# Attention head loop: order of reciprocals, masks and exponentials, and transposes of a 64-row block at 64 columns

**Trace summary.** The page is one execution under the profiler, slowest core; times in us unless marked ns, Lnnn a source line. Parts: engine busy times, 40 slices in busy tenths (PEclk is TensorE's granted clock), DMA queues, the critical chain, the costliest instruction groups (busy, mean ns, idle before and its releaser), DMA issues.

```text
span 1080.8 us, 16584 instructions
## 1 busy us (share of the span) xinstructions
PE 1055.4 (98%) x5718; PEld 928.9 (86%) x5718; DVE 579.5 (54%) x1192; ACT 530.1 (49%) x1174; POOL 399.2 (37%) x615
## 2 busy tenths in 40 slices
PE   7999999999999999999999999998998999999998
PEld 6988888888887878888899888998998988888887
DVE  6788777777653643323232244777778764332323
ACT  5777787787772222222222133667666662222222
POOL 4789888777751511000010134544354331000000
PEclk9999999999999999999999999999999999999999
DMA  5777789778743634223130301342333464434423
GB/s 124 180 211 214 159 227 225 198 213 210 201 124 123 211 88 146 69 79 96 49 98 2 117 20 40 98 170 94 132 132 108 148 222 147 137 105 128 136 79 117
DMA packets 148195, 145.36 MB, mean 134 GB/s; under 512 B 66640, under 2 KB 102992, under 8 KB 148112
## 3 DMA queue, kind: packets, MB, share of 16 engines
q1 hardware_dynamic: 147056, 144.04, 46.3%
q10 hardware_dynamic: 1056, 0.26, 0.1%
HBM read 97.00 MB, written 47.26 MB: 133 GB/s over the span
## 4 chain that ended last, share of the span: by engine, by line
PE 82%; DVE 6%; POOL 4%; ACT 3%; issue 2%; DMA 2%; SPq 1%; ACTq 0%; DVEq 0%; POOLq 0%
PE ps L1581 18%; PE ps L1441 16%; PE ps L1443 16%; PE ps L1442 16%; PE ps L1436 4%; PE ps L1417 4%; PE ps L1401 2%; PE ps L1402 2%; DVE wgo L1138 2%; PE ps L1379 2%; PE ps L1454 1%; POOL probs L734 1%; DMA stage<-in_moe_w_out_dram 1%; DVE late_acts L1243 1%; DVE wv L1138 1%
## 5 line engine op out<-in xcount | busy, mean ns | idle before, releaser
L1581 PE MATMUL ps<-wgo,hid 128*128 128x512 f32 x594 | 140.8, 393 | 1.9 <-DVE hid L1138 1.9
L1581 PEld LDWEIGHTS ps<-wgo,hid 128*128 128x128 f32 x594 | 112.5, 190 | 26.0 <-issue 2.2
L1138 DVE TENSOR_TENSOR hid<-xp,hid 128x512 fp32r<-128x512 f32 (+2 forms) x81 | 51.7, 638 | 126.1 <-ACT hid L1036 126.0
L1441 PE MATMUL ps<-acts,wgo 128*128 128x512 f32 (+2 forms) x306 | 110.6, 361 | 4.2 <-DVE late_vbuf L1138 4.2
L1036 ACT CAST hid<-xp 128x512 fp32r<-128x512 f32 (+1 forms) x80 | 46.1, 578 | 137.2 <-PE ps L1581 136.6
L1442 PE MATMUL ps<-acts,wgo 128*128 128x512 f32 (+2 forms) x306 | 110.4, 361 | 0.0
L1443 PE MATMUL ps<-acts,wgo 128*128 128x512 f32 (+2 forms) x306 | 110.3, 361 | 0.0
L1178 DVE CUSTOM_DVE_ANT_0 probs<-ps,decay 128x576 f32<-128x576 f32 (+4 forms) x160 | 74.7, 486 | 59.2 <-PE ps L1402 57.0
L1076 ACT ACTIVATE sig<-ps 128x512 f32<-128x512 f32 (+1 forms) x60 | 33.3, 555 | 142.5 <-PE ps L1443 142.5
L1441 PE MATMUL ps<-acts,wv 128*128 128x512 f32 (+2 forms) x262 | 102.3, 391 | 0.0
L773 POOL TENSOR_TENSOR xp<-xp 128x512 f32<-128x512 f32 (+1 forms) x28 | 35.7, 1276 | 167.2 <-DMA xp<-x_scratch 166.3
(11 more groups left out here) (199 smaller groups left out, 2440.1 us busy)
## 6 DMA issues: line engine op xcount, KB each, us to landing
hidden_scratch<-late_acts SPq DMA_DIRECT2D x96, 192.0 KB, 1.9
decay<-cum_scratch SPq DMA_DIRECT2D x62, 288.0 KB, 4.7
xp<-hidden_scratch SPq DMA_DIRECT2D x64, 256.0 KB, 2.7
xp<-x_scratch SPq DMA_DIRECT2D x48, 256.0 KB, 4.2
x_scratch<-xo SPq DMA_DIRECT2D x64, 144.0 KB, 3.0
val_scratch<-gval SPq DMA_DIRECT2D x36, 256.0 KB, 2.8
vbuf<-val_scratch SPq DMA_DIRECT2D x36, 256.0 KB, 2.7
stage<-in_moe_w_out_dram SPq DMA_DIRECT2D x28, 256.0 KB, 3.8
```

What stands on the lines that cost most here:

```text
L1138: return nc.vector.tensor_tensor(dst, src, hi_part.bitcast(F32), ALU.subtract)
L1441: nc.tensor.matmul(o, w(0), x(0), start=start, stop=False)
L1581: last = nc.tensor.matmul(o, hid[:, n % 2, a, m * P:(m + 1) * P], out2_w(u)[:, lo, :], start=u == 0 and a + lo == 0, stop=u == U2 - 1 and ...
```

**Starting point.**

| what | value |
|---|---|
| median time of 3 runs | 1080.52 us |
| the profiled execution's own time | 1082.57 us |
| its span | 1080.8 us |
| TensorE matmul busy in the span (share) | 1055.4 us (98%) |
| VectorE, ScalarE, GpSimd busy | 579.5, 530.1, 399.2 us |
| mean granted TensorE clock, of full speed | 0.995 |
| waits that the profile shows for TensorE between 60 and 310 us | GpSimd's copy of k 0.9 us, issue 0.4 us |
| busy in 60 to 100 us (40 us): TensorE, VectorE, ScalarE, GpSimd | 38.23, 32.46, 30.09, 35.46 us |
| busy in 200 to 300 us (100 us): the same | 100.00, 71.89, 77.71, 75.18 us |
| matmul chain by line, share of the span | L1417 4%, L1379 2%, L1436 4% |

**Reference program.**

```python
# attention: B, H, S, D = 4, 8, 576, 64, all float32
scores = (1 / sqrt(D)) * q @ k.transpose(0, 1, 3, 2)
cum = cumsum(log(clip(f, 0.0001, 1.0)), axis=-1)
decay = cum[:, :, :, None] - cum[:, :, None, :]
scores = where(causal, -1e9, scores + decay)
attn = exp(scores - max(scores))
attn = attn / (sum(attn) + 1e-9)
x = (attn @ v).transpose(0, 2, 1, 3).reshape(2304, 512)
# first feed-forward, 512 -> 1536 -> 512
x = (sigmoid(x @ w_gate) * (x @ w_val)) @ w_out
# second feed-forward, 512 -> 2048 -> 512
h = x @ w_in
out = where(h > 0, h, exp(min(h, 0)) - 1) @ w2_out
```

**Change tried.**

`total(s - 1)` is put ahead of `maxima(s, 4)` on VectorE. On GpSimd the mask of tile 2 goes behind the scalings of tiles 0 to 2. On ScalarE the exponentials of tile 2 go ahead of the rounding of turn 4. Two transposes of each head, the last one of `qk_turn` and the first one of turn 1, take their 64 rows that hold data, with a 64x64 identity, in place of 128 rows and a 128x128 identity; one memset of padding is dropped, and two counts of the semaphore it raised fall from 5 to 4.

```diff
--- before.py
+++ after.py
@@ -822,7 +822,7 @@
                 nc.gpsimd.tensor_scalar(part_slot(c)[:, 0], stage[:, c % 4], 1.0, 1.0, ALU.mult, ALU.mult
                                         ).then_inc(s_ohi, 1)
 
-            pool.wait_ge(s_zero, 5)
+            pool.wait_ge(s_zero, 4)
             for s in STEPS:
                 hide(s - 1, 1)
                 hide(s - 1, 0)
@@ -839,10 +839,10 @@
                 if s in X_STEP:
                     add_x(*X_STEP[s])
                 hide(s, 3)
-                hide(s, 2)
                 scale(s - 1, 0)
                 scale(s - 1, 1)
                 scale(s - 1, 2)
+                hide(s, 2)
                 scale(s - 1, 3)
                 scale(s - 1, 4)
 
@@ -1057,8 +1057,8 @@
                 pt_hi(s - 1, 3)
                 exps(s, 3)
                 q_hi(s + 1)
+                exps(s, 2)
                 pt_hi(s - 1, 4)
-                exps(s, 2)
                 exps(s, 1)
                 exps(s, 0)
                 if s == NH - 1:
@@ -1138,7 +1138,6 @@
                 return nc.vector.tensor_tensor(dst, src, hi_part.bitcast(F32), ALU.subtract)
 
             nc.vector.memset(ones, 1.0).then_inc(s_ones, 1)
-            nc.vector.memset(raw[REST:P, :, 4, :, :], 0.0).then_inc(s_zero, 1)
             nc.vector.memset(rawv[REST:P, :, 0, :], 0.0).then_inc(s_zero, 1)
             nc.vector.memset(k2[D:2 * D, :, 1, :].bitcast(F32), 0.0).then_inc(s_zero, 1)
             nc.vector.memset(probs[:, :, 0:P], 0.0).then_inc(s_zero, 1)
@@ -1259,8 +1258,8 @@
                 cut_lo(hid[:, r, 1, 0:w], xp[:, n % 4 // 2, r, 0:w], hid[:, r, 0, 0:w]).then_inc(s_g2lo, 1)
 
             for s in STEPS:
+                total(s - 1)
                 maxima(s, 4)
-                total(s - 1)
                 for c in CUT_STEP.get(s - 1, []):
                     part_lo(c)
                 if s in X_STEP:
@@ -1366,7 +1365,7 @@
         @block.tensor
         def _(pe):
             pe.wait_ge(s_const, 5)
-            pe.wait_ge(s_zero, 5)
+            pe.wait_ge(s_zero, 4)
 
             def qk_turn(h):
 
@@ -1375,8 +1374,9 @@
                 pe.wait_ge(s_raw[h % 3], 64 * (h // 3) + 64)
                 need(pe, s_o, h - 2)
                 for c in range(QT):
-                    both = raw[:, h % 3, c, :, :].rearrange("p a d -> p (a d)")
-                    last = nc.tensor.transpose(flat[:, Q_AT + c * P:Q_AT + (c + 1) * P], both, ident[:, :])
+                    n = P if c < QT - 1 else REST
+                    both = raw[0:n, h % 3, c, :, :].rearrange("p a d -> p (a d)")
+                    last = nc.tensor.transpose(flat[:, Q_AT + c * P:Q_AT + c * P + n], both, ident[0:n, 0:n])
                 last.then_inc(s_qt, 1)
 
             def scores(h, t):
@@ -1409,7 +1409,8 @@
                 need(pe, s_ptlo, {1: TURNS * h, 2: 0, 3: TURNS * h + 1, 4: TURNS * h + 3}[t])
                 if t == 1:
                     pe.wait_ge(s_prob, QT * h + 1)
-                    nc.tensor.transpose(flat[:, t_at(1):t_at(1) + P], probs[:, h % 2, 0:P], ident[:, :])
+                    nc.tensor.transpose(flat[:, t_at(1):t_at(1) + REST], probs[0:REST, h % 2, 0:P],
+                                        ident[0:REST, 0:REST])
                 pe.wait_ge(s_prob, QT * h + t + 1)
                 for kt in range(t + 1):
                     c0 = PCOL[t] + (0 if kt == 0 else START[kt])
```

**Forecast.** GpSimd's scalings were taken to bound the early heads, TensorE's own work the later ones. Reorderings 2.5 us and smaller transposes 2.5 us made 5 us off 1080.5: 1075.6 us, range 1072.5 to 1079.5.

**Effect.** Change in run time: +1.8%.

The changed kernel took 1101.15 us (median of 4 runs, 1100.39 to 1101.62) against 1081.09 us of the kernel before, measured beside it: a ratio of 1.0183, 95% interval 1.0165 to 1.02. It is 20.1 us slower, where 5 us faster had been forecast. The profiled execution took 1101.27 us, its span is 1099.5 us.

A forecast was written before the change was run, and what follows sets the result against it.

The forecast's parts named there:

- The transposes: Two transposes of each head shrink from 0.11 to 0.07 us: 0.08 us a head over 32 heads, 2.5 us saved.
- The early heads: Early steps without feed-forward groups: GpSimd stops waiting for the widest minimum, heads go from 9.52 most of the way to 8.94 us.
- My term of 0.35 to 0.4 us a head: Gain from the reorderings in the early heads that GpSimd's scalings limit, over about 7 heads, 2.5 us.
- The way to slower that I named: VectorE's widest minimum, about 0.4 us later, delays TensorE 0.1 to 0.2 us a head over 21 later heads: about 1083 us; held unlikely.
- reordering buys nothing there: Later steps: TensorE waits for almost nothing, so only less TensorE work gains time, not the reordering.

**Why the prediction was wrong.**

I forecast 1075.6 us, and the change took 1101.15. Two mechanisms of about 10 us each made it slower: transposes of 64 rows among matmuls of 128 rows hold up TensorE's weight loads, and the new order of VectorE's work puts an operation with two inputs in SBUF behind the start of GpSimd's scalings, where it waits for all of them. Both parts of the change stood in my sum as gains of 2.5 us. With the reorderings alone the kernel took 1090.33 us (+9.4), with the 64-row transposes alone 1091.52 us (+10.6), and with both 1101.15 us (+20.1).

**The transposes.** The step was: a transpose of 128 columns takes 0.11 us, a matmul of 64 columns 0.07 us, so two smaller transposes save 0.08 us a head. The price of 0.07 us was read from a matmul with 64 columns but all 128 rows. The change also cut the rows, and TensorE pays for that at the border: from the weight load ahead of the transpose to the one behind it takes 0.58 us with 64 rows and 0.28 us with 128. The load of the 64-row transpose shows 0.19 us of idle time before it, where the load with 128 rows goes out as the matmul ahead of it starts. With two such transposes in each head the later heads went from 9.93 to 10.45 us. Done twice in a row, the second one cost only 0.08 us, so it is the switch that costs and not the transpose. The Trainium skill, TensorEngine Tiling (Array Packing), Key Properties, says that changing the tiling mode drains TensorE; that these 64-row operands are such a change of mode is my reading of the page, and the gaps of 0.17 to 0.19 us ahead of the 64-row loads agree with it. The page gives no price; here it was about 0.25 us for each excursion, (10.45 - 9.93) / 2. Nor was it paid in all 32 heads: with the transposes alone, the seven heads that GpSimd limits took 0.48 us more in all.

**The early heads.** The step was: with the reciprocals first and the mask later, GpSimd's scalings no longer wait for the widest minimum, GpSimd's work stays the same, and heads of 9.52 us go most of the way back to 8.94. The first half came true: GpSimd stopped waiting for the minimum. What was missed is what else was running at that moment. Before, VectorE took the minimum, the reciprocals and then at once the low part of the weights, which so started some 0.3 us ahead of the first scaling and took 0.87 us; it was GpSimd that waited, 1.27 us for a scaling of 0.31. After, the minimum stood between the reciprocals and the low part, the scalings had begun, and the low part lasted 2.8 to 3.0 us, until 0.5 us after the last scaling. It delayed the next minimum, the low parts of the turned tiles and TensorE's transposes of tile 3, and the seven heads that GpSimd limits, the last ones before the groups of the feed-forward begin, took 73.34 us in place of 67.45. Putting the low part back ahead of the minimum brought the kernel with the reorderings from 1090.33 to 1084.02 us, and handed the long wait (2.81 us) to the next such operation of VectorE, the low part of x. The Trainium skill, SBUF — State Buffer, section "SBUF: two separate sides", says that a VectorE operation with two inputs in SBUF and a GpSimd operation that reads SBUF take a shared port pair as an exclusive lock, and that the first to start holds it for its whole instruction and blocks the other. The trace agrees in both directions: with VectorE first, a group of three scalings takes 1.56 us in place of 1.22; with GpSimd first, the low part takes 2.99 us in place of 0.65 to 0.87. It goes beyond the page in one thing: the low part waited for more than one instruction of GpSimd.

**The size of GpSimd's gain.** My term of 0.35 to 0.4 us a head counted the 0.27 us of waiting and the 0.46 us of the mask as time to be had. The mask is not: moved behind three scalings it stands ahead of the last two, and with the mask and the exponentials moved and the reciprocals left in place the kernel took 1081.31 us, no difference, with early heads 0.2 us longer. The reciprocals moved alone gave 1086.01 us; there the low part held up the mask instead, 0.85 us in place of 0.46, and the scalings started 0.4 us later behind the minimum. The gain shows only where nothing collides: with all three moves and the low part of the weights ahead of the minimum, heads in which no x is added took 8.97 us in place of 9.26 (part of this can be time caught up behind the long heads), but heads with x took 10.3 to 10.9 in place of 9.77, and the kernel 1084.02 us. So the step that failed is the one that took GpSimd's and VectorE's work as independent of their order.

**The way to slower that I named.** It was that the minimum, standing behind the reciprocals, would be late by 0.4 us and reach TensorE in the later heads through the turns, to 1083 us in all. A little of it may have come: with the reciprocals moved alone, where every low part stays short, twenty later heads took 1.23 us more, against the 2 to 4 us that I had priced. The loss did not come from there. With all three reorderings and no small transposes the same twenty heads lost 2.9 us, and the four longest (10.6 to 10.8 us) are those in which the low part of the weights waits behind the scalings and the low part of x follows it. Nor was it true that reordering buys nothing there: with the mask and the exponentials moved alone these heads took 1.02 us less.

**Where the two mechanisms met.** In the seven early heads that GpSimd limits (heads 3 to 10) the full change costs the same as the reorderings alone (+5.89 against +5.88 us), since TensorE waits there and the switches are hidden; in heads 10 to 30 it costs about what the transposes alone cost (+9.52 against +8.74), since TensorE is the limit there and hides most of VectorE's waits.

**What to carry to other kernels.**

Before an operand of TensorE is cut to fewer rows, look for a row of the same kernel with that number of rows, not only with that number of columns: fewer columns are cheap, a single matmul of 64 rows among matmuls of 128 cost 0.25 us, and several of them side by side share that price. When an operation of VectorE with both inputs in SBUF stands near work of GpSimd, the order in which the two start belongs to the schedule: check in the timeline who starts first before and after a move, because the loser waits for the whole run of the other's operations. And when one engine no longer waits for another, look at what the other does next: here the next operation slid into the place and cost more than the wait had.

**What the runs showed that I had not expected.**

The low part of the weights did not wait for one operation of GpSimd but for five. In the early head of the changed kernel it was issued at 67.41 us, during the second of the five scalings, and ended at 70.40; the last of the scalings and the mask, which followed one another with no gap, ended at 69.86. GpSimd had passed from one operation to the next four times by then and VectorE had got in at none of these borders. A wait behind a row of short operations is as long as the row. The other way round it was the same: in the kernel before, GpSimd's first scaling, 0.31 us by itself, took 0.76 us where VectorE had one low part in progress and 1.27 us where it had two in a row.

Nor is it only operations with two inputs. The small operation on the sums ahead of the reciprocals has one input in SBUF and takes 0.17 us; where it began while GpSimd was masking (66.16 us in that head) it took 0.38 us and ended with the mask. It stands on the way to GpSimd's scalings. In the kernel before, none of its 32 executions took more than 0.22 us.

The last surprise is the size of the switch on TensorE: the load of 64 rows goes out 0.24 us later than one of 128 rows would (0.38 against 0.14 us behind the load ahead), and the return costs another 0.06 us (0.20 against 0.14), against 0.11 us for the transpose that was to be made cheaper.
